# Decayed k made one step in advance, its transposes behind the outputs' matmuls, the last outputs stored by bank, and the first tile reordered

**Trace summary.** The page is one execution under the profiler, slowest core; times in us unless marked ns, Lnnn a source line. Parts: engine busy times, 40 slices in busy tenths (PEclk is TensorE's granted clock), DMA queues, the critical chain, the costliest instruction groups (busy, mean ns, idle before and its releaser), DMA issues.

```text
span 946.2 us, 14114 instructions
## 1 busy us (share of the span) xinstructions
PE 918.1 (97%) x5138; PEld 744.8 (79%) x5138; DVE 869.3 (92%) x1016; ACT 675.0 (71%) x848; POOL 145.7 (15%) x128
## 2 busy tenths in 40 slices
PE   8977999999999999999999999999999999999997
PEld 7656787877888778887888778888888888888885
DVE  7768899999999999999888899999999999999995
ACT  4599888888778887887897898565655555655652
POOL 0033322222222222222233221000000000000000
PEclk9979999999999999999999999999999999999999
DMA  9956532333222333220204294010010010000000
GB/s 260 237 144 118 112 85 60 86 71 90 56 55 55 88 82 74 64 79 17 84 36 144 89 209 76 33 67 1 0 67 1 1 68 1 34 0 1 34 1 33
DMA packets 42308, 66.58 MB, mean 70 GB/s; under 512 B 4736, under 2 KB 26240, under 8 KB 42240
## 3 DMA queue, kind: packets, MB, share of 16 engines
q1 hardware_dynamic: 38784, 57.23, 21.5%
q0 software_dynamic: 3024, 8.26, 5.1%
q10 hardware_dynamic: 432, 0.20, 0.1%
HBM read 46.80 MB, written 9.44 MB: 59 GB/s over the span
## 4 chain that ended last, share of the span: by engine, by line
PE 72%; DVE 13%; ACT 6%; issue 4%; POOL 2%; DMA 1%; SPq 0%; DVEq 0%; POOLq 0%; ACTq 0%
PE PS L436 11%; PE PS L437 11%; PE PS L438 11%; PE PS L456 10%; PE PS L458 10%; PE PS L457 10%; DVE T L828 2%; POOL T L210 2%; DVE T L818 2%; PE PS L352 2%; PE PS L380 1%; DMA LD<-akq 1%; PE PS L394 1%; DVE GL L833 1%; ACT T L577 1%
## 5 line engine op out<-in xcount | busy, mean ns | idle before, releaser
L436 PE MATMUL PS<-X,WH 128*128 128x512 f32 x576 | 232.4, 403 | 4.2 <-DVE T L789 4.1
L456 PE MATMUL PS<-GH,WH 128*128 128x512 f32 x576 | 224.8, 390 | 4.6 <-DVE GL L833 4.1
L437 PE MATMUL PS<-X,WH 128*128 128x512 f32 x576 | 226.6, 393 | 0.0
L438 PE MATMUL PS<-X,WL 128*128 128x512 f32 x576 | 226.2, 393 | 0.0
L457 PE MATMUL PS<-GL,WH 128*128 128x512 f32 x576 | 224.1, 389 | 0.0
L458 PE MATMUL PS<-GH,WL 128*128 128x512 f32 x576 | 224.1, 389 | 0.0
L586 ACT ACTIVATE GH<-T 128x1024 fp32r<-128x1024 f32 x96 | 101.6, 1059 | 130.1 <-DVE T L828 129.6
L210 POOL TENSOR_TENSOR T<-T 128x512 f32<-128x512 f32 x96 | 126.2, 1317 | 402.0 <-DVE T L818 130.8
L436 PEld LDWEIGHTS PS<-X,WH 128*128 128x128 f32 x576 | 109.3, 190 | 32.2 <-issue 9.0
L577 ACT ACTIVATE T<-T,CA 128x1024 f32<-128x1024 f32 x96 | 110.5, 1151 | 30.1 <-POOL T L210 27.0
L456 PEld LDWEIGHTS PS<-GH,WH 128*128 128x128 f32 x576 | 108.1, 188 | 29.8 <-DVE GL L833 6.2
(11 more groups left out here) (76 smaller groups left out, 1025.1 us busy)
## 6 DMA issues: line engine op xcount, KB each, us to landing
LD<-akq SPq DMA_DIRECT2D x20, 448.0 KB, 4.1
RAW<-w SPq DMA_DIRECT2D x21, 384.0 KB, 5.3
WL<-w POOLq DMA_DIRECT2D x21, 384.0 KB, 5.8
X<-XA SPq DMA_DIRECT2D x42, 144.0 KB, 2.7
x<-XO SPq DMA_DIRECT2D x6, 768.0 KB, 3.8
QK<-x SPq DMA_DIRECT2D x6, 768.0 KB, 4.3
y<-XO SPq DMA_DIRECT2D x6, 768.0 KB, 3.5
LD<-akq SPq DMA_DIRECT2D x20, 224.0 KB, 4.6
```

Source lines behind the costliest of these rows:

```text
L436: e.matmul(h, WH[:, f, wk], XH[:, b, k, :], start=k == 0, stop=False)
L437: e.matmul(h, WH[:, f, wk], XL[:, b, k, :], start=False, stop=False)
L438: last = e.matmul(h, WL[:, f, wk], XH[:, b, k, :], start=False, stop=k == KT - 1)
L456: e.matmul(bank[j], WH[:, f, wj], GH[:, b, :], start=start, stop=False)
```

**Timings so far.**

| what | value |
|---|---|
| median of 3 runs (lowest to highest) | 948.76 us (946.53 to 950.04) |
| time of the profiled execution | 947.96 us |
| span in its profile | 946.2 us |
| TensorE matmul busy | 918.1 us (97%) |
| VectorE busy | 869.3 us (92%) |
| ScalarE busy | 675.0 us (71%) |
| GpSimd busy | 145.7 us (15%) |
| mean TensorE clock granted | 0.99 |

**Computes.**

```
for t in range(S):                                     # attention
    state = alpha[t][:, None] * state + outer(k[t], v[t])
    y[t] = q[t] @ state
# first network: a rational function of h
h = x @ w_in
g = (a0 + a1*h + a2*h^2 + a3*h^3) / (1 + |b0|*|h| + |b1|*h^2 + 1e-6)
x2 = g @ w_out
# second network: h * tanh(softplus(h))
h = x2 @ w_in;  g = h * tanh(log1p(exp(min(h, 20))));  out = g @ w_out
```

**Modification.**

- `decayed_k(c + 2)` runs on VectorE behind the masks of step c + 1, where `decayed_k(c + 1)` ran at the start of the next round; `transpose_k(c + 1)` stands behind `y_end(c)` and ahead of `block_in(n)`.
- Weight block 5 is split with a DMA instead of by TensorE; the splits of blocks 5 to 15 are spread over more places, and the loads of blocks 9 to 15 stand between the loads of steps 4 and 5.
- `numerator` becomes `cubic` and `quadratic`, with other work between the two in places.
- The last two blocks are added to the output bank by bank; ScalarE copies banks 0 and 2, VectorE bank 1, and each bank has its own store.
- In the last round the logarithm stands ahead of `g_high`, and `corrected` behind `n_of_e`. In the last tile of the first network `w_low` stands behind `g_low`.

```diff
-BY_PE = 6
-FIRST = 6
-SPLITS1 = {0: (6, 7, 8), 4: (9, 10, 11, 12), 8: (13, 14, 15)}
+BY_PE = 5
+LATER = {4: (9, 10, 11), 5: (12, 13, 14, 15)}
+SPLITS1 = {1: (5,), 3: (6, 7), 5: (8,), 7: (9, 10), 9: (11, 12), 11: (13, 14), 13: (15,)}
@@ GpSimd
                 elif n % 4 == 1:
-                    e.wait_ge(S["x_low"], SPT + n // SPT + 1)
+                    e.wait_ge(S["g_made"], n // 2)
...
-                for f in SPLITS1.get(n - 3, ()):
+                for f in SPLITS1.get({0: n + 1, 3: n}.get(n % SPT), ()):
                     add_raw(0, f)
@@ SyncE
             load_v(5)
-            for f in range(8, FB):
-                load_w(0, f)
+            load_w(0, 8)
             for c in range(SPT, STEPS):
                 if c + 2 < STEPS:
                     load_kq(c + 2)
                     load_v(c + 2)
                 if c + 3 < STEPS:
                     load_alpha(c + 3)
+                for f in LATER.get(c, ()):
+                    load_w(0, f)
                 lay_x(c)
...
+            e.wait_ge(S["out_high"], 1)
+            e.dma_start(out[0:P, (TILES - 1) * TILE:TOKENS], XO[:, 0:TILE]).then_inc(S["y_out"], 16)
+            e.wait_ge(S["out_low"], 1)
+            e.dma_start(out[P:2 * P, (TILES - 1) * TILE:TOKENS], XO[:, TILE:2 * TILE]).then_inc(S["y_out"], 16)
@@ TensorE
-                        e.wait_ge(S["w1_low"], BY_PE)
+                        e.wait_ge(S["w1_low"], max(f + 1, 4))
...
-                for f in ((), (0,), (1,), (2, 3), (4, 5))[c]:
+                for f in ((), (0,), (1,), (2, 3), ())[c]:
                     split_w(f)
             for n in range(0, BLOCKS, SPT):
                 c = SPT + n // SPT
                 if c < STEPS:
                     new_state(c)
                     y_end(c)
+                if c + 1 < STEPS:
+                    transpose_k(c + 1)
                 block_in(n)
+                if n == 0:
+                    split_w(4)
                 if n >= 6:
                     block_out(n - 6)
-                if c + 1 < STEPS:
-                    transpose_k(c + 1)
                 block_in(n + 1)
...
-            for n in range(2 * BLOCKS, 2 * BLOCKS + 7):
-                block_out(n - 7)
+            for n in range(2 * BLOCKS - 7, 2 * BLOCKS - 2):
+                block_out(n)
+            e.wait_ge(S["g_low"], BLOCKS)
+            for j in range(KT):
+                wj = slice(KT * P + j * P, KT * P + (j + 1) * P)
+                for f in (FB - 2, FB - 1):
+                    b = f % GB
+                    e.matmul(bank[j], WH[:, f, wj], GH[:, b, :], start=False, stop=False)
+                    e.matmul(bank[j], WH[:, f, wj], GL[:, b, :], start=False, stop=False)
+                    last = e.matmul(bank[j], WL[:, f, wj], GH[:, b, :], start=False, stop=f == FB - 1)
+                last.then_inc(S["bank_summed"], 1)
@@ ScalarE, ahead of the rounds
-            w_high(0, 4)
             w1_low(2)
             w1_low(3)
             inverse_decay(5)
...
-            w_high(0, 5)
-            w1_low(4)
-            w1_low(5)
+            w_high(0, 4)
@@ ScalarE, in a round
                 x_high(c)
-                rational(n)
                 if c + 1 < STEPS:
                     copy_kt(c + 1)
+                rational(n)
+                if n == 0:
+                    w1_low(4)
+                for f in SPLITS1.get(n + 1, ()):
+                    w_high(0, f)
+                    w_neg(0, f)
                 rational(n + 1)
...
                 rational(n + 3)
-                for f in SPLITS1.get(n, ()):
+                for f in SPLITS1.get(n + 3, ()):
                     w_high(0, f)
                     w_neg(0, f)
@@ ScalarE, the end
-            copy_out(2 * TILES - 1)
+            e.wait_ge(S["bank_summed"], 1)
+            e.activation(XO[:, 0:TILE], bank[0], ACT.Copy, scale=-1.0).then_inc(S["out_high"], 1)
+            e.wait_ge(S["bank_summed"], 3)
+            e.activation(XO[:, 2 * TILE:3 * TILE], bank[2], ACT.Copy, scale=-1.0).then_inc(S["out_high"], 1)
+            e.wait_ge(S["out_high"], 2)
+            e.dma_start(out[2 * P:3 * P, (TILES - 1) * TILE:TOKENS], XO[:, 2 * TILE:3 * TILE]).then_inc(S["y_out"], 16)
@@ VectorE
             scan(SPT + 1)
-            scan(SPT + 2)
             mask(SPT, 1)
             mask(SPT, 0)
+            decayed_k(SPT + 1)
             for n in range(0, FREE, SPT):
                 c = SPT + n // SPT
                 if n:
                     g_low(n - 4)
                 if c + 1 < STEPS:
                     newton_a(c + 1)
-                    decayed_k(c + 1)
                     newton_b(c + 1)
-                    decayed_state(c + 1)
                 if n:
                     correction(n - 2)
                     quotient(n - 2)
                 if c + 1 < STEPS:
                     decayed_q(c + 1)
-                numerator(n)
+                if n == 0:
+                    scan(SPT + 2)
+                cubic(n)
+                if c + 1 < STEPS:
+                    decayed_state(c + 1)
+                quadratic(n)
                 if n:
                     corrected(n - 2)
+                cubic(n + 1)
                 x_low(c)
-                numerator(n + 1)
+                quadratic(n + 1)
...
                 if c + 1 < STEPS:
                     mask(c + 1, 1)
                     mask(c + 1, 0)
+                if c + 2 < STEPS:
+                    decayed_k(c + 2)
                 correction(n)
                 quotient(n)
...
+            e.wait_ge(S["bank_summed"], 2)
+            e.tensor_scalar(XO[:, TILE:2 * TILE], bank[1], -1.0, None, ALU.mult).then_inc(S["out_low"], 1)
```

More of the change, by code:

```diff
@@ L50 @@
 h_abs h_u h_k e_made q_made w_made p_made logged inverted t_made z_made g_made g_high g_low
-e_clamped n_made x2_out x2_high x2_low out_copied""".split()
+e_clamped n_made x2_out x2_high x2_low out_copied bank_summed out_high out_low""".split()
 def carries(c):
@@ L191, in add_raw @@
                 e.dma_start(WL[:, f, :], w[m, f], accum_op=ALU.add).then_inc(s_wl[f], 16)
-            for f in range(BY_PE, FIRST):
-                add_raw(0, f)
             for n in range(BLOCKS):
@@ L319, in sync_program @@
             e.dma_start(x2_dram[TILES - 1], XO[:, :]).then_inc(S["x2"], 16)
-            for i in range(TILES):
+            for i in range(TILES - 1):
                 if 2 + i < TILES:
@@ L326, in sync_program @@
                             XO[:, :].rearrange("p (a n) -> p a n", a=KT)).then_inc(S["y_out"], 16)
+            e.wait_ge(S["out_high"], 1)
+            e.dma_start(out[0:P, (TILES - 1) * TILE:TOKENS], XO[:, 0:TILE]).then_inc(S["y_out"], 16)
+            e.wait_ge(S["out_low"], 1)
+            e.dma_start(out[P:2 * P, (TILES - 1) * TILE:TOKENS], XO[:, TILE:2 * TILE]).then_inc(S["y_out"], 16)
             e.wait_ge(S["x2"], 16 * TILES)
-            e.wait_ge(S["y_out"], 16 * TILES)
+            e.wait_ge(S["y_out"], 16 * (TILES + 2))
         def tensor_program(e):
@@ L568, in mish, with log_q @@
                 e.activation(work(n, 1)[0], h_bank(n), ACT.Exp).then_inc(S["e_made"], 1)
-            def invert(n):
+            def log_q(n):
                 t1, t2, _, _ = work(n)
@@ L577, in invert, with inverse @@
                 e.activation(t1, t2, ACT.Ln, bias=ONE_EPS if n < BLOCKS else TWO).then_inc(S["logged"], 1)
+            def inverse(n):
+                t1 = work(n)[0]
                 e.wait_ge(S["logged"], n // 2 + 1)
                 e.activation(t1, t1, ACT.Exp, scale=-1.0).then_inc(S["inverted"], 1)
+            def invert(n):
+                log_q(n)
+                inverse(n)
             def g_high(n):
@@ L632, in scalar_program @@
             copy_kt(4)
+            w1_low(2)
             e.wait_ge(S["x_low"], SPT)
@@ L635, in scalar_program @@
                 e.dma_start(to.bitcast(F32), of.bitcast(F32)).then_inc(S["x_laid"], 16)
-            w_high(0, 4)
-            w1_low(2)
             w1_low(3)
@@ L641, in scalar_program @@
             e.activation(CA[:, 6:8], CF[:, 4:6], ACT.Abs).then_inc(S["abs_b"], 1)
-            w_high(0, 5)
-            w1_low(4)
-            w1_low(5)
-            for f in range(BY_PE, FIRST):
-                w_high(0, f)
-                w_neg(0, f)
+            w_high(0, 4)
             for n in range(0, FREE, SPT):
@@ L695, in scalar_program @@
                         w_neg(1, f)
-                g_high(n - 2)
+                if n < 2 * BLOCKS - 2:
+                    g_high(n - 2)
                 if n == BLOCKS + 8:
                     x2_high(TILES + 1)
-                invert(n)
+                log_q(n)
+                if n == 2 * BLOCKS - 2:
+                    g_high(n - 2)
+                inverse(n)
                 if n % FB == 0 and BLOCKS < n < 2 * BLOCKS - FB:
@@ L702, in scalar_program @@
             g_high(2 * BLOCKS - 2)
-            copy_out(2 * TILES - 1)
+            e.wait_ge(S["y_out"], 16 * (TILES - 1))
+            e.wait_ge(S["bank_summed"], 1)
```

(34 more changed lines are left out.)

**Estimate beforehand.** The prediction took TensorE to bound the kernel nearly everywhere. Its terms of 4.5, 2 and 1.5 us summed to 8 us, so 948.8 would become 941 us, range 934 to 949.

**Outcome.** The kernel now needs 1.4% less time.

| kernel | median us | lowest to highest | ratio to the kernel before (95% interval) |
|---|---|---|---|
| before | 948.33 | 946.53 to 950.04 | 1 |
| changed | 935.25 | 934.63 to 936.02 | 0.9863 (0.9842 to 0.9883) |

What follows compares the result with a forecast made beforehand.

Steps and rivals of the forecast that it cites:

- First term, the start: First tile, 60 to 120 us: fewer early splits, spread splits and unwaiting k transposes save 4.5 us, a third of 13.6.
- Second term, the steps: Some 19 steps: transposes between outputs and block remove one TensorE restart, up to 0.18 us each; 2 us counted.
- Third term, the end: Kernel's end: by bank, only a third-width copy follows the last matmul, and the last store is a third; 1.5 us.
- The step that failed: Whole kernel: TensorE, busy 238.78 of 240 us from 240 to 480, leaves room only at first tile's start and end.
- The way to the other side: Each of 19 steps: early k product waits for k and q's load, 1 us each, giving 960 us; slower: chance 0.10.

**Why the prediction was right in direction and too small in size.**

The prediction gave 941 us (934 to 949) and the kernel took 935.25. The range holds it near its lower end. Of 8 us expected, 13.1 came in the medians and 11.9 in the two profiled executions: 5.9 at the start, 1.3 in the steps, 2.6 in a stretch that the sum left out, and 2.1 at the end.

**The main cause.** Half of the gain or more is the first tile of the first network, where loads and splits of the weights were rearranged together. With both put back the kernel took 942.62 us, 7.4 more than changed. Neither half does it alone. With only the loads put back (eight weight loads in a row ahead of the steps' loads) the changed kernel took 942.32 us, 7.1 more. The splits alone are thus worth 0.3 us in the medians (942.62 to 942.32) and 1.7 us in the traces' stretch from step 4 to step 8. The kernel before with only the new loads took 948.79 us, no better than before. The waits stand in parallel. With the loads early, alpha's load for step 7 took 10.7 us to land in the kernel before, and in the changed kernel with only its loads put back 12.9 us, while with the loads late those of its kind took 4.2 us in the median between 30 and 130 us, and 5.9 at most. VectorE's list stood still behind it. With the splits in rows (four of them took ScalarE 6.5 us), ScalarE is late with `g_high`, VectorE with `g_low` and, in the kernel before, with k's product behind it: there TensorE waited 5.5 us for that product once the loads were out of the way. With the product early and the splits in rows TensorE waited for the adding DMA of the splits instead, 8.8 us where the changed kernel has 4.4. So each wait hides the other, and loads and splits had to be changed together. One corner is not measured, all splits as before with the late loads and the early product; what stands for it is that splitting six blocks ahead of the first hidden block cost 2.5 us there, and rows 3.4.

The granted clock does not account for this gain. What the granted clock lacked to 1.00 between 60 and 130 us, times its duration, adds up to 8.5 us before and 3.5 in the changed kernel, but with loads and splits put back it was 3.4 us, and the stretch from step 4 to step 8 took 85.5 us as before.

**First term, the start: 4.5 us expected, 5.9 measured** at the scores of step 8. The term was a third of the matmuls missing between 60 and 120 us, and that its size was not far off is luck. Nothing derived the third, and 2.8 of the 5.9 us were there at the scores of step 5 (51.08 before, 48.33 changed), ahead of that stretch. Between 60 and 120 us 311 matmuls ran instead of 294, worth 2.7 us at the prediction's 6.33 per us. The reasons named with the term were only in part the right ones. Fewer splits by way of TensorE ahead of the first hidden block (two fewer, not one, as block 4 goes behind it) and splits in ones and twos did count (2.5 and 3.4 us when each was undone alone). The loads were not named in the term at all. And the 6.4 us for which the transposes of k wait for VectorE were counted as part of the gain: with the product and the transposes back in their old places the stretch from step 4 to step 8 was 78.2 us, not longer than the 79.1 us of the changed kernel, although the transposes waited 4.2 us again. The late product was a symptom of a VectorE that was late anyway. In the changed kernel the last of these waits had moved to the scores, which wait 3.3 us for VectorE's `decayed_q`.

**Second term, the steps: 2 us expected, 1.3 measured.** The mechanism was right, the size was not. The block's first matmul behind the outputs' group costs 0.43 us, behind the transposes 0.25. But the transposes take 0.53 us behind the outputs, where they took 0.39 between two blocks, and the matmul that they left behind goes from 0.25 to 0.23. In all 1.07 us become 1.01, which is most of the 0.08 us by which a step went from 21.00 to 20.92. From step 8 to step 23 that is 1.3 us. With the transposes alone put back the period was 21.00 again and the kernel took 936.01 us, 0.8 more, with ranges that overlap. The term was too large because it took the restart as gone, where the transposes pay most of it.

**Third term, the end: 1.5 us expected, 2.1 in the traces.** The last copy takes 0.60 us instead of 1.45, and from its end to the end of the span there are 2.6 us instead of 3.9, with stores a third as large. No kernel put this part back alone, so it rests on traces: from VectorE's last clamp to the end the eight kernels with the new end need 19.0 to 19.1 us, and the two with the old one 21.2. The end of VectorE's chain is as before: from its last clamp to its last `g_low` both kernels take 11.3 to 11.4 us, so the new order of logarithm and `corrected` brought nothing.

**The step that failed** is the sentence "Only the start of the first tile and the end leave room". It was read from the stretch of 240 to 480 us. From 480 to 560 us of the kernel before, in the last tile of the first network, TensorE was busy 77.2 of 80 us and waited 2.5 us for `g_low`. The change moves VectorE's split of the second network's weights behind `g_low` there. That stretch, between the fifth and the sixth copy of the output banks, went from 69.2 to 66.7 us, and with that order alone put back it was 69.0, where six other kernels that keep the order have 66.7. These 2.6 us have no term in the sum; they were put at nothing because that stretch was taken to be as full as the one before it.

**The way to the other side** did not come about. The early product of k was to wait for the load of k and q. In the changed kernel VectorE doesn't wait for that load in any round, and its waits for alpha's load, 12.4 us over the span before, are 3.6 us. VectorE did have a wait for a load that mattered, but in the kernel before.

**What stays open.** Four runs with `w_low` put back spread from 938.3 to 943.8 us, and the profiled one, the longest, lost 3.0 us in the first tile and 2.5 us between steps 8 and 23 of the attention, where the edit touches nothing. At 110 to 120 us its granted clock was 0.66, but what started it is not known. How much of the splits' gain hangs on the early product of k is open too, as said above.

**What to carry to other kernels.**

Loads that are needed late, issued early in the queue that also feeds the next step, delay the step. Look in the DMA rows for a small load that took two or three times its usual time, and at what the waiting engine has behind it in its list. When two waits stand side by side on the way to the same engine, removing one can show nothing; try them together before you drop either. And read the stretches where stages change (the last tile of one network, the first of the next) separately, since a long full stretch says nothing about them.

**What the runs showed of the hardware.**

The queue of loads was the surprise. In the changed kernel with only its loads put back, eight weight loads of 384 KB were issued in 4.67 us, and a load of 224 KB issued behind them took 12.94 us, where such loads landed in 4.2 us in the median between 30 and 130 us of the changed kernel. The Trainium skill, page "DMA: Bandwidth & Descriptors", section "Queues, rings and completion order", says that all that SyncE issues goes through one ring on each DMA engine, and that descriptors are consumed there in ring order. The trace agrees, with the 12.94 us behind those loads.

In the same kernel TensorE waited 4.77 us for the masks and ran from 60 to 70 us at a granted clock of 0.50, the lower of its two levels (1.2 GHz); in the changed kernel that stretch had 0.91 and the next 0.74. So a wait of a few microseconds was paid twice: a matmul on the chain took 0.43 us at the lower clock, as in the kernel before at 71 us, and 0.23 us at the full one. The Trainium skill, page "TensorE: Matmul & The Clock Gate", section "What's actually happening", puts it so: "the default state is throttled, and activity releases the throttle." The trace agrees here, with the 0.50 behind the wait.
